# Turning the layers' operands by a store, loads of 32x32 blocks and VectorE's block transposes, in a spectral mixer with two MLPs

## The diff under test

The chunk is no longer transposed on TensorE. SyncE stores it to a DRAM scratch of 512 x 256 floats, then loads it back with 8 DMAs, each of which fills 32 partitions of `blocks` with sixteen 32x32 blocks in their transposed places (each run that is contiguous in DRAM has 32 floats). VectorE then transposes inside the 32x32 blocks, 128x512 at a time, into the same ring entry in PSUM. The turn of u moves from before place 12 to place 13 on ScalarE and VectorE; the store of u is issued at place 11, its loads at place 12, the store of xn at place 15, its loads at place 0 of the next turn. In batch 0, the frequency stage gets four PSUM banks for the forward sums instead of two and its backward matmuls run two pairs behind instead of one; V's load moves behind the first loads of that stage and V's replication behind the stage; the row stage's stores move from ScalarE's queue to SyncE's.

```diff
+TURN = {e[:2]: n for n, e in enumerate(e for e in ENTRY if e[0] in "ux" and e[2] == 0)}
...
+    turn_scr = {x: nc.dram_tensor(f"{x}_scr", [CHUNK, D], F32).ap() for x in "ux"}
...
+        def x_bank(i):
+            return bank[(2 + i) % 4]
...
                 load_f(0)
+                load_w(1)
+                all_stored(PAIRS)
+                for i in range(4):
+                    load_a(i)
+                    if i >= 2:
+                        load_w(i)
+                load_f(1)
                 sp.dma_start(v_raw[:], V).then_inc(v_loaded, 16)
-                load_w(1)
                 sp.dma_start(gains[:], ...).then_inc(gains_loaded, 16)
-                all_stored(PAIRS)
-                for i in range(2):
-                    load_a(i)
-                for i in range(PAIRS):
-                    n = PAIRS + i
-                    if i + 2 < PAIRS:
-                        load_w(i + 2)
-                        load_a(i + 2)
-                    if i == 0:
-                        load_f(1)
+                for i in range(4, PAIRS):
+                    load_w(i)
+                    load_a(i)
...
+            def store_turn(x, c):
+                n = tiles(c)
+                if x == "u":
+                    sp.wait_ge(pair_taken, SUM["mix", c, n // 2 - 1] + 1)
+                else:
+                    sp.wait_ge(xn_ready, NT * c + n)
+                if c:
+                    sp.wait_ge(blocks_taken, KB * (TURN[x, c - 1] + 1))
+                source = tokens[c % 4] if x == "u" else xn
+                sp.dma_start(turn_scr[x][0:n * 128].rearrange("(i p) d -> p i d", p=128), source[:, 0:n, :]).then_inc(turn_stored[x], 16)
+
+            def load_blocks(x, c):
+                n, w = TURN[x, c], tiles(c) * 128
+                sp.wait_ge(turn_stored[x], 16 * (c + 1))
+                wait(sp, blocks_taken, KB * n)
+                for k in range(KB):
+                    for a in range(4):
+                        column = 128 * k + 32 * a
+                        sp.dma_start(blocks[32 * a:32 * a + 32, k, 0:w].rearrange("r (b c) -> r b c", c=32),
+                                     turn_scr[x][0:w, column:column + 32].rearrange("(b r) c -> r b c", r=32)).then_inc(blocks_loaded, 16)
...
+                    if t and p == 0:
+                        load_blocks("x", t - 1)
+                    if c < CHUNKS and p == 11:
+                        store_turn("u", c)
+                    if c < CHUNKS and p == 12:
+                        load_blocks("u", c)
+                    if t < CHUNKS and p == PLACES - 1:
+                        store_turn("x", t)
...
-                if t + 1 < CHUNKS:
-                    round_turned("u", t + 1)
                 for i in range(4):
+                    if t + 1 < CHUNKS and i == 1:
+                        round_turned("u", t + 1)
...
+            def turn(x, c):
+                w = tiles(c) * 128
+                dve.wait_ge(blocks_loaded, 16 * 4 * KB * (TURN[x, c] + 1))
+                for k in range(KB):
+                    e = ENTRY[x, c, k]
+                    wait(dve, lo_done, e - 3)
+                    dve.transpose(ring[e % 4][:, 0:w], blocks[:, k, 0:w]).then_inc(filled, 1)
+                    dve.wait_ge(filled, e + 1)
+                    dve.sem_inc(blocks_taken, 1)
+
             def rest_of_turned(x, c):
                 w = tiles(c) * 128
+                turn(x, c)
...
-            def turn(x, c, source):
-                for k in range(KB):
-                    e = ENTRY[x, c, k]
-                    bank_free(e)
-                    for i in range(tiles(c)):
-                        done = pe.transpose(ring[e % 4][:, i * 128:(i + 1) * 128], source[:, i, k * 128:(k + 1) * 128], ident[:])
-                    done.then_inc(filled, 1)
```

More of the change, by code:

```diff
@@ L228, in spectral_mixer @@
         t_all = mem.sb("t_all", [128, B * D], F32R)
-        ident, copies = mem.sb("ident", [128, 128]), mem.sb("copies", [2 * RANK, 128])
+        copies = mem.sb("copies", [2 * RANK, 128])
         w_1_hi, w_1_lo, w_4_hi, w_4_lo = (mem.sb(n, [P, P], F32R) for n in ("w_1_hi", "w_1_lo", "w_4_hi", "w_4_lo"))
@@ L265, in spectral_mixer @@
         turned_hi, turned_lo = (mem.sb(f"turned_{p}", [128, KB, CHUNK], F32R) for p in ("hi", "lo"))
-        xn = mem.sb("xn", [128, NT, D])
+        xn, blocks = mem.sb("xn", [128, NT, D]), mem.sb("blocks", [128, KB, CHUNK])
         stats, moments = mem.sb("stats", [128, NT, 6]), mem.sb("moments", [128, NT, 2])
@@ L302, in spectral_mixer @@
         newton, xn_ready = mem.sem("newton"), mem.sem("xn_ready")
+        turn_stored = {x: mem.sem(f"{x}_stored") for x in "ux"}
+        blocks_loaded, blocks_taken = mem.sem("blocks_loaded"), mem.sem("blocks_taken")
         block = ctx.enter_context(nc.Block())
@@ L410, in first_batch @@
                 sp.dma_start(copies[:], copies_in).then_inc(const_loaded, 16)
-                sp.dma_start(ident[:], eye).then_inc(const_loaded, 16)
                 for i in range(PAIRS):
@@ L442, in first_batch @@
                         load_c(i + A_IN)
+                    sp.wait_ge(rows_copied, i + 1)
+                    sp.dma_start(token_rows[0][i], a_out[n % A_OUT][:]).then_inc(a_out_stored[n % A_OUT], 16)
                 all_stored(3 * PAIRS)
@@ L511, in _ @@
             load_tokens(0)
+            store_turn("u", 0)
+            load_blocks("u", 0)
             sp.wait_ge(matrix_split, 8)
@@ L518, in _ @@
                     transform(PLACES * t + p)
-                    if t == 0 and p == 8:
+                    if t == 0 and p == 10:
                         load_late(1)
@@ L543, in first_batch @@
                     act.dma_start(a_columns[0][i], a_out[i % A_OUT][:]).then_inc(a_out_stored[i % A_OUT], 16)
+                for i in range(PAIRS):
+                    n = PAIRS + i
+                    if i >= PAIRS - 8:
+                        m, k = divmod(i - PAIRS + 8, 4)
+                        act.wait_ge(raw_loaded[m], 16)
+                        act.activation(piece(m, k, 0), raw[m][:, k * 512:(k + 1) * 512].rearrange("p (m d) -> p m d", d=D),
+                                       ACT.Copy).then_inc(matrix_rounded, 1)
+                    act.wait_ge(a_out_stored[n % A_OUT], 16 * (n // A_OUT))
+                    act.wait_ge(c_summed, i + 1)
+                    act.activation(a_out[n % A_OUT][:], bank[4 + i % 2][:P, :], ACT.Copy).then_inc(c_copied, 1)
+                    act.wait_ge(c_copied, i + 1)
+                    act.dma_start(c_units[0][i], a_out[n % A_OUT][:].rearrange("p (u d) -> p u d", u=2)).then_inc(a_out_stored[n % A_OUT], 16)
                 for k in range(PER_BATCH):
@@ L550, in first_batch @@
                     act.activation(v_tail[:, low, low * REST:(low + 1) * REST], bank[6][:, 0:REST], ACT.Copy).then_inc(v_rounded, 1)
[L551 to L562, removed]
                 def round_c(i):
@@ L577, in first_batch @@
                     act.activation(a_out[n % A_OUT][:], bank[i % 2][:P, :], ACT.Copy).then_inc(rows_copied, 1)
-                    act.wait_ge(rows_copied, i + 1)
-                    act.dma_start(token_rows[0][i], a_out[n % A_OUT][:]).then_inc(a_out_stored[n % A_OUT], 16)
                 copy_t(0)
@@ L795, in first_batch @@
                                       ALU.subtract).then_inc(g_split, 1)
+                dve.wait_ge(cross_cleared, A_CROSS)
+                for i in range(PAIRS):
+                    h = i // (PAIRS // 2)
+                    dve.wait_ge(a_f_loaded[h], 16 * (4 if h else 9))
+                    wait(dve, c_summed, i - A_DIRECT + 1)
+                    wait(dve, y_ready, i - A_CROSS + 1)
+                    dve.wait_ge(x_summed, i + 1)
+                    multiply(x_bank(i), a_direct[i % A_DIRECT], a_cross[i % A_CROSS], a_f[:, i]).then_inc(multiplied, 1)
                 lower = slice(2 * RANK, 4 * RANK)
@@ L804, in first_batch @@
                     dve.tensor_tensor(to, bank[6][lower, 0:REST], to.bitcast(F32), ALU.subtract).then_inc(v_split, 1)
[L805 to L812, removed]
                 for i in range(PAIRS):
@@ L911, in normalise @@
                 dve.wait_ge(newton, 5 * c + 5)
-                if c:
-                    dve.wait_ge(filled, ENTRY["x", c - 1, KB - 1] + 1)
+                wait(dve, turn_stored["x"], 16 * c)
                 for i in range(n):
@@ L944, in _ @@
                     transform(g + 8 + p)
-                if t + 1 < CHUNKS:
-                    rest_of_turned("u", t + 1)
                 for i in range(4):
+                    if t + 1 < CHUNKS and i == 1:
+                        rest_of_turned("u", t + 1)
                     if t < CHUNKS and i == 0:
@@ L970, in first_batch @@
                     pe.matmul(bank[2 + s][:P, :H * RANK // 2], w_turned[:], u_raw[:, of], start=True, stop=True).then_inc(g_summed, 1)
-                pe.wait_ge(const_loaded, 32)
+                pe.wait_ge(g_split, 2)
+                for i in range(PAIRS + 2):
+                    if i < PAIRS:
```

(27 more changed lines are left out.)

## What the kernel has to compute

```python
batch, seq, dim, rank = 4, 3136, 256, 32          # fp32 throughout; seq = 56 * 56
X = np.fft.rfft(x, axis=1)                        # along the sequence
x = np.fft.irfft(X * (filt_r + 1j * filt_i)[None], n=seq, axis=1)
h = x.transpose(0, 2, 1) @ U @ V                  # U: seq x 32, V: 32 x seq
u = x + h.transpose(0, 2, 1)
y = u + np.maximum(u @ w_ch1, 0.0) @ w_ch2        # 256 -> 1024 -> 256   (layers "a")
mu, var = mean(y), mean((y - mu) ** 2)            # over dim, per token
xn = (y - mu) / np.sqrt(var + 1e-06) * g_ln
out = y + np.maximum(xn @ w_ch1b, 0.0) @ w_ch2b   # 256 -> 1024 -> 256   (layers "b")
```

## Where the time went without the edit

| | before |
|---|---|
| median time | 1488.98 us |
| profiled execution | 1489.06 us, span 1487.2 us |
| TensorE matmul busy | 1405.3 us (94%), 8784 matmuls |
| VectorE busy | 752.3 us (51%) |
| ScalarE busy | 518.9 us (35%) |
| GpSimd busy | 354.9 us (24%) |
| moved by DMA | 134.76 MB in 85728 packets, mean 91 GB/s |

### Profiler output for the unedited kernel

The page is one execution under the profiler, slowest core; times in us unless marked ns, Lnnn a source line. Parts: engine busy times, 40 slices in busy tenths (PEclk is TensorE's granted clock), DMA queues, the critical chain, the costliest instruction groups (busy, mean ns, idle before and its releaser), DMA issues.

```text
span 1487.2 us, 21812 instructions
## 1 busy us (share of the span) xinstructions
PE 1405.3 (94%) x8784; PEld 1232.5 (83%) x8784; DVE 752.3 (51%) x1385; ACT 518.9 (35%) x943; POOL 354.9 (24%) x286
## 2 busy tenths in 40 slices
PE   5755869999999999999999999999999999999998
PEld 1434659989988989989888889999889899898998
DVE  2742356775344356775244366784344434444443
ACT  2114434344344334343344343442441322222222
POOL 2241225553222225442222224542210000000000
PEclk9767879999999999999999999999999999999999
DMA  9935543441333333331323342431320000000000
GB/s 258 235 97 173 168 128 109 124 126 52 97 96 95 115 109 100 107 111 45 119 80 100 103 117 85 127 91 44 122 85 1 29 29 29 29 1 29 22 15 22
DMA packets 85728, 134.76 MB, mean 91 GB/s; under 512 B 10440, under 2 KB 51276, under 8 KB 85484
## 3 DMA queue, kind: packets, MB, share of 16 engines
q1 hardware_dynamic: 78684, 123.73, 27.9%
q10 hardware_dynamic: 6944, 9.64, 2.0%
HBM read 81.95 MB, written 51.38 MB: 90 GB/s over the span
## 4 chain that ended last, share of the span: by engine, by line
PE 91%; DMA 3%; DVE 2%; POOL 2%; ACT 2%; issue 1%; SPq 0%; ACTq 0%; DVEq 0%
PE all_bank L104 15%; PE all_bank L105 15%; PE all_bank L106 15%; PE all_bank L1100 13%; PE all_bank L1101 12%; PE all_bank L1102 12%; PE all_bank L1077 3%; PE all_bank L995 1%; DMA pre_v_raw<-in_moe_V 1%; POOL pre_direct L717 1%; PE all_bank L977 1%; PE all_bank L1116 1%; PE all_bank L1013 1%; PE all_bank L1012 1%; POOL all_w_parts L722 1%
## 5 line engine op out<-in xcount | busy, mean ns | idle before, releaser
L1100 PE MATMUL all_bank<-all_w_parts,all_hidden_hi 128*128 128x256 f32 x1568 | 444.6, 284 | 0.0
L1101 PE MATMUL all_bank<-all_w_parts,all_hidden_lo 128*128 128x256 f32 x1568 | 440.5, 281 | 0.0
L1102 PE MATMUL all_bank<-all_w_parts,all_hidden_hi 128*128 128x256 f32 x1568 | 440.1, 281 | 0.0
L666 ACT ACTIVATE all_hidden_hi<-all_bank 128x512 fp32r<-128x512 f32 (+1 forms) x400 | 235.8, 590 | 535.1 <-PE all_bank L106 534.8
L870 DVE SCALAR_TENSOR_TENSOR all_hidden_lo<-all_bank,all_hidden_hi 128x512 fp32r<-128x512 f32 (+1 forms) x400 | 270.4, 680 | 295.3 <-ACT all_hidden_hi L666 294.2
L104 PE MATMUL all_bank<-all_turned_lo,all_w_parts 128*128 128x512 f32 (+1 forms) x800 | 314.3, 393 | 2.5 <-DVE all_turned_lo L864 2.5
L105 PE MATMUL all_bank<-all_turned_hi,all_w_parts 128*128 128x512 f32 (+1 forms) x800 | 313.9, 392 | 0.0
L106 PE MATMUL all_bank<-all_turned_hi,all_w_parts 128*128 128x512 f32 (+1 forms) x800 | 313.7, 392 | 0.0
L1100 PEld LDWEIGHTS all_bank<-all_w_parts,all_hidden_hi 128*128 128x128 f32 x1568 | 295.4, 188 | 1.4 <-issue 0.3
L1101 PEld LDWEIGHTS all_bank<-all_w_parts,all_hidden_lo 128*128 128x128 f32 x1568 | 295.7, 189 | 0.8
L1102 PEld LDWEIGHTS all_bank<-all_w_parts,all_hidden_hi 128*128 128x128 f32 x1568 | 295.6, 189 | 0.0
(11 more groups left out here) (110 smaller groups left out, 1420.8 us busy)
## 6 DMA issues: line engine op xcount, KB each, us to landing
all_chunks<-tokens_scr SPq DMA_DIRECT2D x24, 512.0 KB, 4.2
out_y<-all_chunks SPq DMA_DIRECT2D x24, 512.0 KB, 3.0
all_in<-in_x SPq DMA_DIRECT2D x42, 224.0 KB, 3.1
a_scr<-all_out SPq DMA_DIRECT2D x42, 224.0 KB, 2.2
all_in<-a_scr SPq DMA_DIRECT2D x42, 224.0 KB, 3.5
c_scr<-all_out SPq DMA_DIRECT2D x42, 224.0 KB, 2.5
all_in<-c_scr SPq DMA_DIRECT2D x42, 224.0 KB, 3.3
tokens_scr<-all_out SPq DMA_DIRECT2D x42, 224.0 KB, 2.2
```

The source lines that it names most:

```text
L666: act.activation(hidden_hi[:, m, 0:w], ring[e % 4][:, 0:w], ACT.Relu).then_inc(hi_done, 1)
L1100: pe.matmul(to, hidden_hi[:, m, token], lo, start=m == 0, stop=False)
L1101: pe.matmul(to, hidden_lo[:, m, token], hi, start=False, stop=False)
L1102: done = pe.matmul(to, hidden_hi[:, m, token], hi, start=False, stop=m == M - 1)
```

## Expected

TensorE was taken as the bound over most of the run, busy in all 840 us from 260 to 1100. Sum: 1489 - 45 (transposes) - 16 (batch 0) + 24 (exposed trips) + 8 (steady loop) = 1460 us, range 1425 to 1530.

## Timing with the edit

New time over old: 1.0232, so slower.

| | before | after |
|---|---|---|
| median time | 1488.26 us (1487.07 to 1491.98) | 1522.75 us (1520.85 to 1527.29) |
| ratio after / before | | 1.0232, 95% interval 1.0202 to 1.0261 |
| profiled span | 1487.2 us | 1525.5 us |
| TensorE matmul busy | 1405.3 us, 8784 matmuls | 1384.8 us, 8392 matmuls |
| VectorE busy | 752.3 us | 820.8 us |

What follows compares the result with a forecast made beforehand.

Steps and rivals of the forecast that it cites:

- The transposes: TensorE, every turn: eight transposes take some 0.93 us; 49 full turns make about 45 us that leave the path.
- Batch 0: Frequency stage of batch 0: earlier loads, a deeper pipeline and V's replication put behind it give 16 us less.
- Trips that nothing covers: Before chunk 0, before chunk 1 and before the last layer b: round trips exposed, about 8 us each, 24 in all.
- The steady loop: From mix to the first layer a: about 17 us of other matmuls mostly hide the round trip; 8 us allowed.
- The sentence on the other side: Loop: 128 B pieces make loads exceed 15 us, waiting VectorE and ScalarE hold up copies; 1550 us; slower 0.22.

## Review

### Why the prediction was wrong

The forecast was 1460 us and faster; the kernel took 1522.75 us and is slower. Of its four terms two held, and one decided against it.

- **The transposes: held.** It counted 0.93 us for a turn of eight, 45 us in all. With as many stores, loads and VectorE transposes, but the loads started earlier, from the kernel's input, and without waiting for the store, a late turn of the loop took 45.6 us against 47.4 us before, which is this size; over the 23 turns from chunk 1 to chunk 24 it was 37 of 43 us.
- **Batch 0: held, a little small.** It counted 16 us; batch 0's new order alone, with every transpose left on TensorE, gave 19 us (1468.9 against 1487.8 us). With the turns moved as well the order is worth 14 us (1522.8 against 1536.2 us).
- **Trips that nothing covers: somewhat small.** It counted 24 us for the start and the end. By the starts of the normalisation, the changed kernel is 11 us behind the new order alone at chunk 0 (205.1 against 194.2 us) and 21 us at chunk 1 (266.3 against 245.1), and behind chunk 24 it takes 9 us more (30.6 against 21.3). That is 30 us.
- **The steady loop: the step that failed.** The prediction put about 17 us of other matmuls between the low-rank term and the next first layer a, set against them a store of 3.0 us and loads of 6 to 12 us, said that the round trip was "mostly hidden", and allowed 8 us for the whole loop. The trip is not hidden, and this is the main cause of the outcome: from chunk 1 to chunk 24 the changed kernel is 66 us slower than the same kernel with as many stores, loads, small pieces and transposes but no wait for the store before the loads (1228.6 against 1162.6 us), and in all it takes 1522.8 us where that one takes 1446.7 us. 59 of the 66 us fall into the 16 turns up to chunk 17, which have transform steps, and 7 us into the 7 turns after them.

Why the slack was misjudged can be read in one turn. The 17 us were right: between the low-rank term, which left TensorE at about 704.0 us, and its wait at 721.8 us there were 17.8 us of other matmuls. But the path beside them was longer than a store and loads. VectorE begins the sum only at 708.91 us, 4.9 us after the term, behind the hidden parts that stand before it. Then come the sum (1.3), the store (3.3), seven issues in a row before the last one (3.5), the landing of the last (2.4), and two transposes, rounding and low part (3.1), to 722.5 us: 13.6 us. The prediction costed the store and the loads, about as they came out, and left the 4.9 us before the sum, the sum, the transposes and the rounding, over 9 us, out of the path.

TensorE did not even wait for this operand there. ScalarE and VectorE work in order: ScalarE idled 9.16 us at u's rounding while the rounding of a transform step stood behind it, which GpSimd and then TensorE needed first. From the start of the sum to that matmul (723.71) it was 14.8 us, and TensorE had other work for 12.9 of them; the 1.9 us of difference are its wait. In the last turns, which have no transform steps, it does wait for the operand itself, 5.2 us in five turns.

That it is a matter of slack, and not of load, is shown by moving the start of the trip one place earlier with no operation added or removed: 1469.7 us, 53 us faster, while the same move with all turns on TensorE gave nothing (1467.5 against 1468.9 us). That the waiting engines held up other work was one part: with their part of the turn moved behind place 14 the kernel took 1506.8 us, 16 us less, although TensorE then waited 70.6 us for the operand, which the move itself had made later.

The sentence on the other side named the right mechanism, engines that wait in order and hold up the transform's copies, with a wrong condition: it asked for a load of over 15 us. From the first issue of the eight loads to the first transpose it was 6.3 us on the mean (4.2 us of issuing and about 2 us more to land), the low end of the 6 to 12 us estimated. The small pieces alone were worth 27 us (1495.5 us with the same loads in 2 KB rows). What made the loop slower was a sum of ordinary parts, each of a few microseconds, set against slack of the same size. Part of it is the clock: in the 840 us in which TensorE was always busy before, it is idle for 39 us and its mean granted clock falls from 1.00 to 0.98.

On the length of such a trip the Trainium skill, page "DMA: Bandwidth & Descriptors", section "Anatomy of one DMA — SWDGE (gpsimd) path", fits a DMA as about 2.0 us plus its bytes at 436 GB/s. By that, as an estimate, 512 KB take 3.2 us and 64 KB 2.15 us; this trace, where the DMAs were issued by SyncE instead, has medians of 3.2 us for u's store and 2.3 us for the loads from issue to landing and agrees; its other DMAs of 512 KB took 3.0 to 4.1 us. What the fit does not contain is the issuing of eight in a row, 4 us here. The same page, section "Why small descriptors are slow (HBM only)", puts a fixed overhead on each small piece; the kernel whose loads took rows of 2 KB agrees in direction, with 1.9 against 2.3 us to landing.

### What to carry to other kernels

Moving work off the bound engine through DRAM replaces throughput by latency: add up the whole trip, from the first producer to the last consumer with every issue in a row, and set it against what the bound engine and the engines that wait in order still have to do from the moment the trip can start. Add also what stands behind the waiting engines in their queues. In the turn read above 14.8 us stood against 12.9 us of other work; by such differences and the lower clock behind the gaps the turns alone made the kernel 48 us slower, and the same trip started one place earlier, with batch 0's new order, gave 1469.7 us. Where only some of the trips are covered, move only those: with the turns of xn alone, but for the last chunk, the kernel took 1451.7 us, and with three operands left on TensorE and the early start it took 1441.7 us, 3.1% under the one before.

### What the runs showed that was not expected

- Issuing is a visible part of a trip. SyncE took 0.49 us for each load of 512 small pieces and 0.42 us for each of 32 long rows; eight in a row were 4.2 and 3.8 us on the mean. The row of one source line, for the changed kernel (ns min/median/max):

```profile
L533 SPq DMA_DIRECT2D all_blocks<-u_scr x200: 302/488/1791, 142.4 to 1454.9; - x100
```

- 4096 pieces of 128 B per turn, 200,000 in the run, did not hold TensorE up by their load: with the DMA share at 0.52 and 318,580 packets the kernel whose loads did not wait for the store kept TensorE busy in 838.5 of 840 us.
- VectorE's transpose of 128x512 floats within 32x32 blocks, from SBUF to PSUM, took 0.727 us, against 0.69 us for a sum of the same shape. On TensorE eight transposes of 128x128 floats took 0.93 us, and they turn two such tiles.
- Gaps of a few microseconds in TensorE's work can cost more than themselves. With the gap of 3.36 us that ended at 901.59 the granted clock fell to 0.50, where it stayed until about 907 us, and the turn from 893.7 to 958.8 us had 0.95 on the mean; the same turn without gaps had 1.00. In the turns of the changed kernel whose only gap was about 1 us (ending at 438.8 and at 1178.6) the clock stayed at 1.00.
